# Attention and two expert layers on one core: weight loads moved to ScalarE's queue, pads signalled per pair of experts, transposes between the tail products

### What is the reference?

```python
# inputs: q, k, v [2, 5056, 256]; expert weights w1 [8, 256, 1024], w2 [8, 1024, 256] for each layer
qn = q / (norm(q, axis=1) + 1e-6);  kn = k / (norm(k, axis=1) + 1e-6)
a = softmax(kn.transpose(0, 2, 1) @ qn / tau)          # 256 x 256 per batch
x = (v @ a).reshape(10112, 256)

# layer 1: expert by cosine with expert_emb
logits = normalized(x) @ normalized(expert_emb).T / moe_tau
e = argmax(logits);  gate = softmax(logits)[e]
x = gate * (relu(x @ w1[e]) @ w2[e])                   # each token by its own expert

# layer 2: other weights
logits = x @ w_gate;  e = argmax(logits);  gate = softmax(logits)[e]
out = gate * sigmoid(x @ w_output_gate)[e] * (relu(x @ w1[e]) @ w2[e])
```

### Which lines change?

- Padding has one semaphore for each pair of experts, used by both layers. SyncE pads two regions, loads the rows of pairs 1 and 2, each after its own pair's pads, and then pads the other two of its four regions.
- In the second layer ScalarE issues the weights of tail experts 4 to 7 and those of the first full expert, at fixed places in its tail loop; before, SyncE did for 5 to 7 and the first full one, and ScalarE issued those of 4 at the end of the first layer.
- In both layers ScalarE, instead of SyncE, issues the next expert's weights at the start of each expert of full tiles.
- TensorE transposes the next tile's rows behind the first of a pair's two second products, not ahead of both.

```diff
-        padded = [sem(f"padded{m}") for m in range(2)]
+        padded = [sem(f"padded{n}") for n in range(TP)]
...
 # SyncE
-                for e in range(0, E, 2):
-                    pad_region(sp, m, e, padded[m])
+                for n in range(2):
+                    pad_region(sp, m, SUB * n, padded[n])
...
-                sp.wait_ge(padded[m], 16 * E)
-
                 def load_tails(n):
                     if n > 2:
                         sp.wait_ge(L.xT_ready, n - 1)
+                    sp.wait_ge(padded[n - 1], 16 * SUB * (m + 1))
...
                 load_tails(1)
                 load_tails(2)
+                for n in range(2, TP):
+                    pad_region(sp, m, SUB * n, padded[n])
...
                 else:
-                    next_w1(5, 0)
-                    next_w2(5, 0)
                     load_tails(3)
-                    next_w1(6, 1)
-                    next_w2(6, 1)
-                    next_w1(7, 2)
-                    next_w2(7, 2)
                     load_tails(4)
-                    load_first_expert()
...
                 def before_expert(pair, par, pairs):
-                    e = sp.value_load(plan[m][0:1, EXPERT, bass.ds(2 * pair + par, 1)], min_val=0, max_val=E - 1)
-
-                    def do():
-                        hold(sp, L.w1_split, 2 * pair + (par + 1))
-                        hold(sp, L.w2_split, 2 * pair + (par + 1))
-                        at = nc.s_assert_le(2 * pair + (par + 1), E - 1)
-                        after = sp.value_load(plan[m][0:1, EXPERT, bass.ds(at, 1)], min_val=0, max_val=E - 1)
-                        load_weights(sp, m, after, 1 - par)
-
-                    unless_last(sp, pair, par, pairs, do)
-                    return e
+                    return sp.value_load(plan[m][0:1, EXPERT, bass.ds(2 * pair + par, 1)], min_val=0, max_val=E - 1)
...
 # ScalarE
-                for e in range(1, E, 2):
-                    pad_region(act, m, e, padded[m])
+                for n in range(TP):
+                    pad_region(act, m, SUB * n + 1, padded[n])
                 take_tail_xT(L, 1)
+                if m == 1:
+                    load_tail_w1(act, m, 4)
+                    load_tail_w2(act, m, 4)
...
+                        if m == 1 and (n, i) in ((2, 0), (2, 2)):
+                            if i == 0:
+                                act.wait_ge(L.tail_half_done, 1)
+                            else:
+                                act.wait_ge(L.tile_done, 2)
+                            load_tail_w1(act, m, 5 + i // 2)
+                            load_tail_w2(act, m, 5 + i // 2)
+                        if m == 1 and (n, i) == (3, 0):
+                            act.wait_ge(L.tile_done, 3)
+                            load_tail_w1(act, m, 7)
+                            load_tail_w2(act, m, 7)
+                        if m == 1 and (n, i) == (3, 2):
+                            act.wait_ge(order_ready, m + 1)
+                            load_weights(act, m, act.value_load(plan[m][0:1, EXPERT, 0:1], min_val=0, max_val=E - 1), 0)
...
+                def before_expert(pair, par, pairs):
+                    def do():
+                        hold(act, L.w1_split, 2 * pair + (par + 1))
+                        hold(act, L.w2_split, 2 * pair + (par + 1))
+                        at = nc.s_assert_le(2 * pair + (par + 1), E - 1)
+                        e = act.value_load(plan[m][0:1, EXPERT, bass.ds(at, 1)], min_val=0, max_val=E - 1)
+                        load_weights(act, m, e, 1 - par)
+
+                    unless_last(act, pair, par, pairs, do)
...
-                each_tile(act, m, lambda *a: None, body, tile, big, (None, behind))
+                each_tile(act, m, before_expert, body, tile, big, (None, behind))
...
-                    for e in (3, 4):
-                        load_tail_w1(act, 1, e)
-                        load_tail_w2(act, 1, e)
+                    load_tail_w1(act, 1, 3)
+                    load_tail_w2(act, 1, 3)
...
 # TensorE, tails
-                    transpose_x(L, n + 1)
                     pe.wait_ge(L.y_ready, n)
                     for s in range(SUB):
...
                         if m == 0 and s == 0:
                             y_rank(n)
+                        if s == 0:
+                            transpose_x(L, n + 1)
```

More of the change, by code:

```diff
@@ L513, in load_first_expert @@
                     sp.wait_ge(order_ready, m + 1)
[L514 to L520, removed]
+                    sp.wait_ge(L.tile_done, 2)
                     e = sp.value_load(plan[m][0:1, EXPERT, 0:1], min_val=0, max_val=E - 1)
```

### Where does the old version spend its time?

How to read it: one execution, slowest core, us unless ns; L and a number is a source line. 1 busy time by engine, 2 the same in 40 slices (tenths; PEclk the granted TensorE clock), 3 DMA queues, 4 the chain that set the end, 5 groups by cost and what they waited for, 6 DMA issues and landing times.

```text
span 1379.3 us, 28427 instructions
## 1 busy us (share of the span) xinstructions
PE 1268.0 (92%) x10126; PEld 1239.0 (90%) x10127; DVE 726.6 (53%) x2528; ACT 491.8 (36%) x1171; POOL 327.5 (24%) x461
## 2 busy tenths in 40 slices
PE   7997844979999999999999984899999999999996
PEld 6887744969999999999999984799999999999996
DVE  5677871245655655655555652144444455444454
ACT  5556851223232333433233321222323343332343
POOL 1005773112122121212212122122222222222222
PEclk9998986989999999999999996999999999999998
DMA  8755556761111111111111136611111131111130
GB/s 305 286 204 200 195 197 228 273 235 40 39 39 46 32 47 39 40 39 39 43 35 47 35 119 242 223 33 43 46 46 46 46 103 42 46 46 43 43 107 28
DMA packets 75222, 137.57 MB, mean 100 GB/s; under 512 B 8836, under 2 KB 54799, under 8 KB 74160
## 3 DMA queue, kind: packets, MB, share of 16 engines
q1 hardware_dynamic: 54336, 92.68, 20.4%
q0 software_dynamic: 12288, 31.74, 6.2%
q10 hardware_dynamic: 8560, 12.68, 2.6%
HBM read 101.02 MB, written 38.57 MB: 101 GB/s over the span
## 4 chain that ended last, share of the span: by engine, by line
PE 77%; DMA 3%; SPq 1%; issue 1%; POOL 1%; DVE 1%; ACTq 0%; POOLq 0%; ACT 0%; DVEq 0%
PE ps L1515 32%; PE ps L1500 32%; PE ps L1409 3%; PE ps L1455 3%; PE ps L1423 2%; DMA x_in<-dispatched 2%; PE ps L1446 2%; PE ps L1416 1%; POOL dispatched L627 1%; DMA x_in_even<-dispatched 1%; DMA dispatched<-y_out,y_pos_i 0%; DMA dispatched<-pad_rows 0%; SPq L493 0%; SPq L414 0%; SPq L492 0%
## 5 line engine op out<-in xcount | busy, mean ns | idle before, releaser
L869 ACT ACTIVATE h_hi<-ps 128x256 fp32r<-128x256 f32 x624 | 240.0, 385 | 635.3 <-PE ps L1500 624.2
L1515 PE MATMUL ps<-w_hi,h_hi 128*128 128x256 f32 x1248 | 362.5, 290 | 0.0
L1267 DVE SCALAR_TENSOR_TENSOR h_lo<-ps,h_hi 128x256 fp32r<-128x256 f32 x624 | 264.0, 424 | 186.4 <-ACT h_hi L869 175.4
L1500 PE MATMUL ps<-xT_hi,w_hi 128*128 128x256 f32 x1248 | 358.5, 287 | 1.4 <-DVE w_lo L998 1.2
L1515 PE MATMUL ps<-w_hi,h_lo 128*128 128x256 f32 x1248 | 352.7, 283 | 0.0
L1515 PE MATMUL ps<-w_lo,h_hi 128*128 128x256 f32 x1248 | 352.7, 283 | 0.0
L1500 PE MATMUL ps<-xT_hi,w_lo 128*128 128x256 f32 x1248 | 351.3, 281 | 0.0
L1500 PE MATMUL ps<-xT_lo,w_hi 128*128 128x256 f32 x1248 | 351.0, 281 | 0.0
L1515 PEld LDWEIGHTS ps<-w_lo,h_hi 128*128 128x128 f32 x1248 | 238.8, 191 | 0.0
L1515 PEld LDWEIGHTS ps<-w_hi,h_lo 128*128 128x128 f32 x1248 | 238.6, 191 | 0.0
L1515 PEld LDWEIGHTS ps<-w_hi,h_hi 128*128 128x128 f32 x1248 | 238.4, 191 | 0.0
(11 more groups left out here) (220 smaller groups left out, 1674.7 us busy)
## 6 DMA issues: line engine op xcount, KB each, us to landing
x_in<-dispatched SPq DMA_DIRECT2D x80, 264.0 KB, 2.7
raw<-in_moe_w_dram SPq DMA_DIRECT2D x16, 1024.0 KB, 7.5
arena<-in_moe_w_dram SPq DMA_DIRECT2D x12, 1024.0 KB, 11.3
arena<-in_q_dram SPq DMA_DIRECT2D x13, 640.0 KB, 4.9
arena<-in_k_dram SPq DMA_DIRECT2D x13, 640.0 KB, 6.1
v_sb<-in_moe_w_dram SPq DMA_DIRECT2D x6, 1024.0 KB, 5.1
v_sb<-in_v_dram SPq DMA_DIRECT2D x4, 1280.0 KB, 7.5
v_sb<-in_v_dram SPq DMA_DIRECT2D x4, 1152.0 KB
```

Of the source, the lines that this page charges most:

```text
L869: nc.scalar.activation(h_hi[:, c, :], h_ps(c, SUB * P), ACT.Relu).then_inc(h_hi_ready[c], 1)
L1267: V.scalar_tensor_tensor(h_lo[:, c, :], h_ps(c, SUB * P), 0.0, h_hi[:, c, :], op0=ALU.max, op1=ALU.subtract).then_inc(h_ready[c], 1)
L1500: last = T.matmul(h_ps(c, SUB * P), w1_halves[w][:, par, d, c * P:(c + 1) * P], x_halves[x][:, d, :], start=(d == 0 and at == 0), stop=(d ...
L1515: last = T.matmul(y_ps[:, s * C:(s + 1) * C], h_halves[h][:, c, s * P:(s + 1) * P], w2_halves[w][:, par, c, :], start=(c == 0 and at == 0) ...
```

### What were the times without the change?

| | |
|---|---|
| median of 3 runs | 1380.35 us (1380.13 to 1381.87) |
| the profiled execution | 1381.11 us, span 1379.3 us |
| TensorE matmul busy | 1268.0 us, 92% |
| VectorE busy | 726.6 us, 53% |
| ScalarE busy | 491.8 us, 36% |
| GpSimd busy | 327.5 us, 24% |
| TensorE's idle time before the transposes of L1409, waiting for `x_in` | 56.2 us, 4 waits |
| mean granted clock | 0.964 |

### What was predicted before the run?

The prediction took TensorE, busy 92% of the span, to bound the kernel. Its terms, 9.9 + 7.0 + 3 + 1.5 - 1.5 - 1 = 18.9 us gained, gave 1361.5 us, range 1354 to 1369.

### What happened to the run time?

Change in run time: -1.3%.

The changed kernel took 1362.83 us (median of 4 runs, 1362.29 to 1365.63) beside 1381.11 us for the kernel before (4 runs, 1380.13 to 1383.42): ratio 0.9869, 95% interval 0.985 to 0.9888, so 18.3 us or 1.3% faster. Its profiled execution was the slowest of the four, 1365.63 us with a span of 1363.9 us. TensorE is busy for 1266.6 us (93%; 1268.0 before), and its idle time for `x_in` fell from 56.2 us in 4 waits to 38.4 in 2. The two waits that are left are those at the start of the tails.

A forecast was written before the change was run, and what follows sets the result against it.

The forecast's parts named there:

- first layer's tails: End of the first layer's tails: 10.4 us back from the rows' wait and low clock, less 0.5 VectorE, 1.5 ScalarE.
- changes of expert: At the other dozen changes of expert, TensorE has four banks (2.9 us) ahead of ScalarE's issues; 1 us lost in all.
- later transposes: At the end of the tails, transposes come one product (about 3.5 us) later, so the rows should be there.
- Second layer's tails: End of the second layer's tails: 7.5 us back from the rows' wait and slow products, less 0.5 for VectorE: 7.0.
- Start of the second layer: Two pads ahead of the rows give about 3 us; a shorter scatter with 2 MB less weights gives some 1.5 us.
- The way to slower: ScalarE's issues and register loads delay each of 14 experts' first h 1.5 us; with late rows 1384 us; slower 0.03.

### Why was the prediction right, and where it missed?

The forecast was 1361.5 us (1354 to 1369), and the kernel took 1362.83. The direction, the places and most of the sum held. Two terms were too big, that of the first layer's tails above all, and a small one, for the changes of expert, was not needed. That the total came so near is in part luck, as the last paragraph of this part says.

**Main cause: the rows of the first full tile no longer come late.** In the kernel before TensorE stood 8.16 us in the first layer and 5.34 us in the second for the rows of the first full tile, which SyncE had issued behind weight loads. With nothing of the change but the pads' part these waits were there (7.50 and 6.17 us), and the kernel took 0.9983 of the time before. With the weight loads moved as well, and the transposes left where they were, it took 0.9857 (0.9828 to 0.9885): 1.26% or 17 us from the moved loads alone, in the profiled executions 6.3 us in the first layer's tails, 1.4 us at the change to the second layer and 9.1 us in its tails. The rows' landing time fits. Here are the row loads of the first full tile in the first layer, with their size and the us from issue to landing: in the kernel before, with 2 MB of weights ahead of them on SyncE's queue, and in a kernel where SyncE issues the same 2 MB right behind them:

```profile
x_in<-dispatched SPq DMA_DIRECT2D x1, 264.0 KB, 15.1
...
x_in<-dispatched SPq DMA_DIRECT2D x1, 264.0 KB, 5.4
```

In both cases another 2 MB were under way on ScalarE's queue. It was the order in the queue, then, and not the traffic. Of the 15.1 us, 3.54 were the issue itself, which took 0.39 us with the rows ahead. The Trainium skill, "DMA: Bandwidth & Descriptors", section "Queues, rings and completion order", says that each DMA engine takes the descriptors of a ring in their order. The two landing times agree with that.

**The later transposes were credited too much.** The prediction counted on them to give the rows one product (about 3.5 us) more. They do hide late rows: with all loads back on SyncE and the transposes late the kernel took 0.9914 of the time before, against 0.9983 with both undone. But with the rows early there is nothing left to hide, and putting the transposes back gave 1361.47 us against 1362.83 (0.9857 against 0.9869, not told apart), no loss. The two parts are substitutes, and their worth does not add.

**Second layer's tails: 7.0 us forecast, 7.0 measured.** The prediction took the wait of 5.34 us and 2.2 us of low clock, less 0.5 us for VectorE. The stage, from the layer's first transposes to those behind its first full tile, went from 64.0 to 56.9 us. The 0.5 us for VectorE's first split behind the rows showed as a wait of 0.82 us. The agreement to a tenth is luck: with the pads' part alone, which leaves the weight loads and the transposes as they were, the same stage took 65.7 us, with a wait of 6.17 us for the rows.

**First layer's tails: mis-sized.** The prediction took 10.4 us for the wait and the clock, less 0.5 for VectorE and 1.5 for ScalarE, 8.4 us in all. (It wrote that the full tile's product waits 8.16 us for its rows; what waits is the transposes of these rows, ahead of the last tail products.) The stage gave 4.8 us in the profiled execution and 7.0 in that of the kernel with the pads put back. TensorE did reach the full tile's first product 10.5 us sooner (298.01 to 287.54), and gave part of it back at once. I had counted VectorE's first split (2.5 us) but not what stands behind it in program order: the routing of the last pair and the second split, so that y_sb was made at 290.9 us and TensorE waited 2.59 us for it. VectorE in the changed kernel, start and us: the first split, the second, and y_sb (w_lo are the low halves):

```profile
284.67 2.48 DVE L1002 TENSOR_TENSOR w_lo<-raw,w_hi 128x512 fp32r<-128x512 f32 x4
...
288.43 2.49 DVE L995 TENSOR_TENSOR w_lo<-raw,w_hi 128x512 fp32r<-128x512 f32 x4
...
290.91 0.87 DVE L1162 TENSOR_SCALAR y_sb<-ps,tag_now 128x256 f32<-128x256 f32 x2
```

And ScalarE's issues of the next expert's weights cost it more than the 1.5 us forecast:

```profile
290.17 0.70 ACTq L374 DMA_DIRECT2D raw<-in_moe_w_dram  x1
290.96 1.25 ACTq L375 DMA_DIRECT2D raw<-in_moe_w_dram  x1
292.39 0.66 ACT L874 ACTIVATE h_hi<-ps 128x256 fp32r<-128x256 f32 x2 [8.39 <-issue]
```

They took 1.95 us, behind 4 MB issued on the same queue in the 7 us before, and with them on SyncE the first h_hi came 3.0 us sooner, at 289.37 us. These two limits lie at nearly the same height. With VectorE's splits made early the wait moved to ScalarE (4.33 us, 1363.68 us in all); with ScalarE's issues taken away it stayed with VectorE (2.62 us, 1365.32 us, part of which is a loss in the second layer); with both, the stage fell to 69.1 us and the kernel to 1356.67 us. The rest of the lost time is the clock, which after the idle time went to its lower level for some 6 us; with the transposes put back, where two waits of 1.20 and 1.96 us stood in place of those of 0.83 and 2.59, it stayed at 1.00, and the stage took 72.8 us instead of 76.0.

**Start of the second layer: 4.5 us forecast, 3.3 measured.** The prediction took 3 us for two pads instead of four ahead of the first rows, and 1.5 us for a shorter scatter with 2 MB of weights less beside it. With the pads put back the stage was 1.9 us longer, where I had 3; what is left, 1.4 us, answers to the 1.5 us for the lighter traffic: the scatter beside the weights took 5.86 to 6.26 us in the kernels with these 2 MB and 4.40 to 4.54 without. The kernel before with the pads' part alone took 0.9983 (0.9972 to 0.9994) of the time before.

**Changes of expert: 1 us of loss forecast, none measured.** The full tiles' stages took 516.7 and 471.3 to 471.4 us in every profile, with ScalarE or SyncE issuing the weights. The way to slower, ScalarE holding back each expert's first h by 1.5 us, did not come about. That the four banks of products ahead of it cover the issues, as the prediction had it, fits this; no run takes the banks away.

In the medians the gain is 18.3 us, near the forecast 18.9, while the profiled executions, from which the stages are read, differ by 15.4 us; the profiled one of the changed kernel was 2.8 us above its median. How much of that lay in the clock of the first layer's tails can't be said from one trace.

### What carries over to other kernels?

A short transfer that the busiest engine awaits is best issued ahead of long ones, or the long ones on another queue; here that was worth 1.26%. When two parts of a change hide the same wait, undo each by itself and both together before crediting either. When a wait of several microseconds goes, read what every other engine does in program order over the next tile: here two engines were late by nearly the same amount, and mending one of them won nothing.

### What did the runs show of the hardware?

- The same issue can cost its engine very different times. ScalarE's two issues of 1 MB each took 0.38 and 0.43 us where little was ahead of them (884.48 us in the changed kernel), and 1.67 and 1.27 us in the first layer, with 4 MB issued just before on the same queue, in the kernel where VectorE splits first. SyncE's issue of 264 KB of rows took 3.54 us behind two weight loads in the first layer of the kernel before, but 0.37 us in its second layer, behind four of them issued within 6 us. So weights ahead on the queue alone don't make an issue long, and what else does is open.
- A wait of 2.6 to 4.3 us in TensorE's stream was followed by some 6 us at 1.2 GHz in three executions (granted clock 0.53 and 0.50 in the changed kernel's windows), but the nearly same wait, 2.61 us, in the kernel with the pads put back cost less: 73.7 us for the stage instead of 76.0. Its windows show a shorter stretch at the lower level:

```profile
290.00:293.00 3.00, 2.65 (x15) 2.65 (x16) 1.44 (x5) 1.40 (x4) 0.97 (x1) 0.66 1.02 389
293.00:296.00 3.00, 3.00 (x23) 3.00 (x22) 0.95 (x3) 0.90 (x3) 0.00 (x0) 0.77 1.10 357
296.00:299.00 3.00, 3.00 (x28) 3.00 (x27) 2.02 (x11) 1.76 (x4) 0.61 (x1) 1.00 1.02 391
```
